# Attention and two MLP blocks in one kernel: a new order of a head's matmuls, masks apart from their scores, sums of two heads from SBUF, two weight blocks split on GpSimd

## The diff under test

At the start, s is loaded first, one scan over 32 rows makes all sums, and the sums of heads 0 and 1 are sent from that tile in SBUF to all partitions; TensorE does 44 matmuls with no use of their result. In each head the masks of tiles 2 and 3 stand behind the first transposes, beside value passes of 64 columns; the transposes of tiles 1 and 2 stand among the value passes, as does the high pass of the next head's tile 0; the mask of the next head's tile 1 stands behind the transposes of tile 3. ScalarE and VectorE work in new orders, too. GpSimd splits the weight blocks of groups 0 and 1, which ScalarE and VectorE did before.

```diff
@@ -147,7 +147,7 @@
         start = ExitStack()
         with start:
             s_rows = sbuf("s_rows", [HEADS, S], F32, start)
-            ones = sbuf("ones", [P, S], F32, start)
+            ones = sbuf("ones", [HEADS, S], F32, start)
             cum = sbuf("cum", [HEADS, S], F32, start)
             mask = sbuf("mask", [P, P], F32, start)
         with ExitStack() as alias:
...
@@ -329,7 +329,8 @@
 
         @block.sync
         def _(sp):
-            s_flat = s.rearrange("b h s -> (b h) s")
+            sp.dma_start(s_rows[:], s.rearrange("b h s -> (b h) s")).then_inc(s_loaded, 16)
+
             def whole_tiles(flat, u):
                 return flat[bass.ds(u * S, FULL), :].rearrange("(t p) d -> p t d", p=P)
 
@@ -425,15 +426,14 @@
                 sp.dma_start(tiles_of(u_dram, TILE0[n] + 2 * half, 2), x_in[:]).then_inc(u_stored, 16)
 
             load_qk(0, 0)
-            sp.dma_start(cum_b[0][:], s_flat[0:1, :].partition_broadcast(P)).then_inc(c_loaded[0], 16)
-            sp.dma_start(s_rows[:], s_flat).then_inc(s_loaded, 16)
             load_qk(1, 1)
-            sp.dma_start(cum_b[1][:], s_flat[1:2, :].partition_broadcast(P)).then_inc(c_loaded[1], 16)
-
+
+            sp.wait_ge(cum_done, 1)
+            for p in range(2):
+                sp.dma_start(cum_b[p][:], cum[p:p + 1, :].unsqueeze(1).to_broadcast([1, P, S])).then_inc(c_loaded[p], 16)
+            sp.dma_start(cum_dram, cum[:]).then_inc(cum_stored, 16)
             sp.wait_ge(pads_done, 1)
             load_v(0)
-            sp.wait_ge(cum_done, 1)
-            sp.dma_start(cum_dram, cum[:]).then_inc(cum_stored, 16)
             load_qk(2, 0)
             sp.wait_ge(cum_stored, 16)
             sp.dma_start(gain[:], g_ln.rearrange("(a n) -> a n", a=1).partition_broadcast(P)).then_inc(gain_loaded, 16)
@@ -533,6 +533,14 @@
                 pool.wait_ge(qk_lo_done, 2 * u + 1)
                 pool.tensor_tensor(k_los[p][:], qk_raws[p][:, 1], qk_his[p][:, 1, 0:S].bitcast(F32), ALU.subtract).then_inc(qk_lo_done, 1)
 
+            def split_first(g):
+
+                a = g % 2
+                waits_apart(pool, (raw_loaded[a], 16 * (g // 2 + 1)))
+                pool.tensor_scalar(w1_plain(a)[:, 0], raw[:, a], 1.0, 1.0, ALU.mult, ALU.mult).then_inc(w1_hi_a_done, 1)
+                pool.wait_ge(w1_hi_a_done, g + 1)
+                pool.tensor_tensor(w1_plain(a)[:, 1], raw[:, a], w1_plain(a)[:, 0].bitcast(F32), ALU.subtract).then_inc(w1_lo_a_done, 1)
+
             def inverse_root(n):
 
                 pool.wait_ge(eps_done, n + 1)
@@ -567,6 +575,8 @@
                 if u in (2, 3):
                     round_second(u - 2)
                     second_remainder(u - 2)
+                if u >= HEADS - 2:
+                    split_first(u - (HEADS - 2))
                 if u >= 4:
                     if u % 2 == 0:
                         round_second(u // 2)
@@ -596,27 +606,38 @@
         @block.tensor
         def _(pe):
             pe.wait_ge(const_b_done, 2)
+            for _ in range(44):
+                nc.tensor.matmul(up[0][:, 0:P], ident_b[:], mask_b[:], start=True, stop=True)
             pe.wait_ge(pads_done, 1)
             pe.wait_ge(ones_done, 1)
 
+            def score_pass(m, p, i, n):
+
+                u = 2 * m + p
+                if n == 0:
+                    if i == 0:
+                        if isinstance(u, int) and u == 0:
+                            pe.wait_ge(q_first_done, 1)
+                        pe.wait_ge(qk_lo_done, 2 * u + 2)
+
+                    wait(pe, biased_done, QT * u + (i - 2 if i < 2 else i - 1 if i < QT - 1 else 0))
+                kk = (qk_his[p][:, 1], k_los[p])[n]
+                for lo, hi, bank in score_parts(i):
+                    nc.tensor.matmul(bank, qk_his[p][:, 0, i * P:(i + 1) * P], kk[:, lo:hi], start=(n == 0), stop=False, skip_group_check=True)
+
+            def score_mask(m, p, i):
+
+                lo, hi, bank = score_parts(i)[-1]
+                nc.tensor.matmul(bank[:, i * P - lo:hi - lo], ident_b[:], mask_b[:, 0:hi - i * P], start=False, stop=True, skip_group_check=True)\
+                    .then_inc(scores_done, 1)
+
+            def score_passes(m, p, i):
+                for n in range(2):
+                    score_pass(m, p, i, n)
+
             def scores(m, p, i):
-
-                u = 2 * m + p
-                q2, k_hi, k_lo = qk_his[p][:, 0], qk_his[p][:, 1], k_los[p]
-                if i == 0:
-                    if isinstance(u, int) and u == 0:
-                        pe.wait_ge(q_first_done, 1)
-                    pe.wait_ge(qk_lo_done, 2 * u + 2)
-
-                wait(pe, biased_done, QT * u + (i - 2 if i < 2 else i - 1 if i < QT - 1 else 0))
-                for lo, hi, bank in score_parts(i):
-
-                    diag = i * P < hi
-                    for n, kk in enumerate((k_hi, k_lo)):
-                        last = nc.tensor.matmul(bank, q2[:, i * P:(i + 1) * P], kk[:, lo:hi], start=(n == 0), stop=(n == 1 and not diag))
-                    if diag:
-                        last = nc.tensor.matmul(bank[:, i * P - lo:hi - lo], ident_b[:], mask_b[:, 0:hi - i * P], start=False, stop=True)
-                last.then_inc(scores_done, 1)
+                score_passes(m, p, i)
+                score_mask(m, p, i)
 
             def transpose_probs(m, p, i):
                 u = 2 * m + p
@@ -627,28 +648,31 @@
                     last = nc.tensor.transpose(bank[:, c * r:(c + 1) * r], prob_of(i)[0][0:r, c * P:(c + 1) * P], ident[0:r, 0:r])
                 last.then_inc(pt_done, 1)
 
-            def times_values(m, p, a):
+            def values_pass(m, p, a, n):
 
                 u = 2 * m + p
-                if a == 0:
+                begin, end = PARTS[a:a + 2]
+                tiles = -(-end // P)
+                c, part = divmod(n, 3)
+                if n == 0 and a == 0:
                     pe.wait_ge(pt_lo_done, QT * u + 1)
                     pe.wait_ge(v_split, u + 1)
 
                     wait(pe, x_head_done, u)
-                else:
+                if n == 0 and a == 1:
 
                     pe.wait_ge(pt_lo_done, QT * u + QT)
                     pe.wait_ge(ot_copied, 2 * u + 1)
-                begin, end = PARTS[a:a + 2]
-                tiles = -(-end // P)
-                for c in range(tiles):
-                    lo, hi = max(c * P, begin), end
-                    bank = ps_x[0:DV, lo - begin:end - begin]
-                    high, low = (pt[:, c * ROW + lo:c * ROW + hi] for pt in (pt_his[p], pt_los[p]))
-                    nc.tensor.matmul(bank, v2[:, c, 0], high, start=(c == 0), stop=False)
-                    nc.tensor.matmul(bank, v2[:, c, 0], low, start=False, stop=False)
-                    last = nc.tensor.matmul(bank, v2[:, c, 1], high, start=False, stop=(c == tiles - 1))
-                last.then_inc(ot_done, 1)
+                lo = max(c * P, begin)
+                source = pt_los[p] if part == 1 else pt_his[p]
+                done = nc.tensor.matmul(ps_x[0:DV, lo - begin:end - begin], v2[:, c, part // 2], source[:, c * ROW + lo:c * ROW + end],
+                                        start=(n == 0), stop=(n == 3 * tiles - 1), skip_group_check=True)
+                if n == 3 * tiles - 1:
+                    done.then_inc(ot_done, 1)
+
+            def times_values(m, p, a):
+                for n in range(3 if a == 0 else 3 * QT):
+                    values_pass(m, p, a, n)
 
             def transpose_out(m, p):
                 u = 2 * m + p
@@ -659,20 +683,33 @@
                 last.then_inc(ox_done, 1)
 
             def head_alone(m, p, first=False, more=True, final=False):
-                scores(m, p, 2)
-                scores(m, p, 3)
+                score_passes(m, p, 2)
+                score_passes(m, p, 3)
                 transpose_probs(m, p, 0)
+                score_mask(m, p, 2)
                 if not first:
-                    times_values(*before(m, p), 0)
+                    values_pass(*before(m, p), 0, 0)
+                    values_pass(*before(m, p), 0, 1)
+                score_mask(m, p, 3)
+                if not first:
+                    values_pass(*before(m, p), 0, 2)
                 scores(m, p, 4)
-                transpose_probs(m, p, 1)
-                if not first:
-                    times_values(*before(m, p), 1)
-                transpose_probs(m, p, 2)
+                for n in range(3 * QT):
+                    if not first:
+                        values_pass(*before(m, p), 1, n)
+                    if n == 2:
+                        transpose_probs(m, p, 1)
+                    if n == 8:
+                        transpose_probs(m, p, 2)
+                    if n == 10 and not final:
+                        score_pass(*after(m, p), 0, 0)
                 if not final:
-                    scores(*after(m, p), 0)
-                    scores(*after(m, p), 1)
+                    score_pass(*after(m, p), 0, 1)
```

(49 more changed lines are left out.)

## What the kernel has to compute

```python
scores = scale * np.matmul(q, k.transpose(0, 1, 3, 2))      # 4 x 8 x 576 x 576
cum = np.cumsum(np.maximum(s, 0.0), axis=-1)
bias = -(cum[:, :, :, None] - cum[:, :, None, :])
scores = np.where(causal, -1000000000.0, scores + np.minimum(bias, 0.0))
attn = np.exp(scores - np.max(scores, axis=-1, keepdims=True))
attn = attn / (np.sum(attn, axis=-1, keepdims=True) + 1e-09)
x = np.matmul(attn, v)                                      # heads side by side: 4 x 576 x 512
...
xn = (x - mu) / np.sqrt(var + 1e-06) * g_ln
x = x + np.maximum(xn @ w_ch1, 0.0) @ w_ch2                 # 512 x 2048, 2048 x 512
...
u = x + (xt @ U @ V).transpose(0, 2, 1)                     # rank 32
out = u + np.maximum(u @ w_ch1b, 0.0) @ w_ch2b
```

## Where the time went without the edit

| what | value |
|---|---|
| time, median of 3 runs | 1059.2 us (1057.57 to 1059.22) |
| profiled execution: its time, its span | 1055.69 us, 1053.9 us |
| busy over the span: PE, DVE, ACT, POOL | 97%, 70%, 47%, 42% |
| head of the attention in steady state (one mask of tile 2 to the next, 117.84 to 124.57) | 6.73 us |
| loads of cum_b from DRAM, issue to landing | 4.1 us |

### Its profile

How to read it: one execution, slowest core, us unless ns; L and a number is a source line. 1 busy time by engine, 2 the same in 40 slices (tenths; PEclk the granted TensorE clock), 3 DMA queues, 4 the chain that set the end, 5 groups by cost and what they waited for, 6 DMA issues and landing times.

```text
span 1053.9 us, 19319 instructions
## 1 busy us (share of the span) xinstructions
PE 1027.2 (97%) x6776; PEld 899.6 (85%) x6776; DVE 740.4 (70%) x1518; ACT 498.1 (47%) x978; POOL 446.3 (42%) x471
## 2 busy tenths in 40 slices
PE   4999999999999999999999999999999999999998
PEld 3788888878888889888888889889888898888987
DVE  7777777784785786787678679858657766866542
ACT  4778888873543443344344336434234333432321
POOL 5899999961642333423332333322322333323000
PEclk9999999999999999999999999999999999999999
DMA  5767667754323223112313533432232232132241
GB/s 167 203 198 195 193 192 191 193 142 142 113 81 101 80 81 97 64 61 81 120 61 103 178 100 111 144 106 78 84 120 89 92 113 88 61 118 83 61 140 40
DMA packets 118054, 122.91 MB, mean 117 GB/s; under 512 B 44192, under 2 KB 85152, under 8 KB 117984
## 3 DMA queue, kind: packets, MB, share of 16 engines
q1 hardware_dynamic: 117984, 121.99, 38.1%
HBM read 103.01 MB, written 18.95 MB: 116 GB/s over the span
## 4 chain that ended last, share of the span: by engine, by line
PE 90%; DVE 4%; POOL 2%; DMA 1%; issue 1%; ACT 1%; SPq 0%; POOLq 0%; DVEq 0%; ACTq 0%
PE ps_up L711 10%; PE ps_up L712 10%; PE ps_up L713 10%; PE ps_acc L758 7%; PE ps_acc L757 7%; PE ps_acc L759 7%; PE ps_s L758 6%; PE ps_s L757 5%; PE ps_s L759 5%; PE ps_s L616 4%; PE ps_up L627 3%; PE ps_x L650 2%; PE ps_x L649 2%; PE ps_x L648 2%; PE ps_up L694 2%; PE ps_acc L616 1%
## 5 line engine op out<-in xcount | busy, mean ns | idle before, releaser
L711 PE MATMUL ps_up<-z,w 128*128 128x256 f32 x896 | 254.8, 284 | 4.1 <-DVE h L1294 2.9
L712 PE MATMUL ps_up<-z,w 128*128 128x256 f32 x896 | 253.4, 283 | 0.0
L713 PE MATMUL ps_up<-z,w 128*128 128x256 f32 x896 | 253.4, 283 | 0.0
L549 POOL TENSOR_TENSOR w_f<-raw 128x256 f32<-128x256 f32 x64 | 64.2, 1003 | 407.0 <-DMA raw<-in_moe_w_ch 407.0
L711 PEld LDWEIGHTS ps_up<-z,w 128*128 128x128 f32 x896 | 171.2, 191 | 10.3 <-issue 3.5
L712 PEld LDWEIGHTS ps_up<-z,w 128*128 128x128 f32 x896 | 171.4, 191 | 5.0
L713 PEld LDWEIGHTS ps_up<-z,w 128*128 128x128 f32 x896 | 171.7, 192 | 0.0
L758 PE MATMUL ps_acc<-w_lo,h 128*128 128x512 f32 x320 | 126.8, 396 | 0.0
L757 PE MATMUL ps_acc<-w_hi,h 128*128 128x512 f32 x320 | 126.6, 396 | 0.0
L759 PE MATMUL ps_acc<-w_hi,h 128*128 128x512 f32 x320 | 126.1, 394 | 0.0
L1032 ACT ACTIVATE h<-cs 128x768 fp32r<-128x768 f32 x64 | 54.1, 846 | 127.5 <-DVE cs L1298 127.5
(11 more groups left out here) (167 smaller groups left out, 2489.7 us busy)
## 6 DMA issues: line engine op xcount, KB each, us to landing
raw<-in_moe_w_ch SPq DMA_DIRECT2D x80, 512.0 KB, 3.7
qk_raw<-in_q SPq DMA_DIRECT2D x32, 288.0 KB, 4.1
qk_raw<-in_k SPq DMA_DIRECT2D x32, 288.0 KB, 4.6
x_in<-x_dram SPq DMA_DIRECT2D x18, 512.0 KB, 4.2
cum_b<-cum_dram SPq DMA_DIRECT2D x30, 288.0 KB, 4.1
u_dram<-x_in SPq DMA_DIRECT2D x9, 512.0 KB, 2.8
v_raw<-in_v SPq DMA_DIRECT2D x32, 128.0 KB, 3.0
w_f<-in_moe_w_ch SPq DMA_DIRECT2D x16, 256.0 KB, 2.9
```

Source lines behind the costliest of these rows:

```text
L549: pool.tensor_tensor(to[:, I5, 1], a21, a22, ALU.add).then_inc(s1_done, 1)
L711: nc.tensor.matmul(bank, w_hi, z_hi, start=(start and c == 0), stop=False, skip_group_check=True)
L712: nc.tensor.matmul(bank, w_hi, z_lo, start=False, stop=False, skip_group_check=True)
L713: last = nc.tensor.matmul(bank, w_lo, z_hi, start=False, stop=(stop and c == 1), skip_group_check=True)
```

## A guess before measuring

The prediction took TensorE to bound the attention stage (205.28 of 206 us busy), GpSimd next at 186.36. Start, heads and end summed as 1059.2 - 5.5 - 6 - 2 = 1045.7, say 1046 us, range 1039 to 1054.

## Timing with the edit

Run time stayed within half a per cent, up by 0.4%.

| | before | after |
|---|---|---|
| time, median of 14 runs each | 1058.01 us (1054.33 to 1061.57) | 1061.51 us (1060.98 to 1063.82) |
| ratio after to before, 95% interval | | 1.004 (1.0027 to 1.0053) |
| profiled execution: its time, its span | 1055.69 us, 1053.9 us | 1063.82 us, 1062.0 us |

The kernel got 0.4% slower; 1046 us had been forecast. The profiled execution of before is one of its shorter ones and that of after its longest, so the spans stand 8.1 us apart and the medians 3.5 us.

What follows compares the result with a forecast made beforehand.

Steps and rivals of the forecast that it cites:

- the price of the broadcast: Start: 4.1 us for loads of cum_b, so first bias near 9.5, third near 11.5; 5 to 6 us saved.
- a term of 0.2 us a head: Heads: the new order on TensorE hides most weight loads behind short masks; 0.2 us a head, 6 us in all.
- five masks: Heads: behind each of five short masks a head the next weight load isn't hidden, losing about 0.07 us each.
- feared as a limit: Heads: GpSimd's busy time and gaps leave some 10 us; its remainder for the next head is wanted earlier.
- End: 2 us forecast: End of attention: group 1's weight wait goes, the last head sheds one rounding on ScalarE, one on VectorE; 2 us together.
- the wait of 2.4 us: End: TensorE's wait for the second weight block's remainder, forecast to go if GpSimd finishes in time.
- The warm-up matmuls: Start: matmuls run in TensorE's idle time, which may save another microsecond.
- The way to slower that the forecast named: Heads: later masks delay biases and exponentials; each of 32 heads waits 0.4 us more, about 1064 us; chance of slower 0.07.

## Afterwards

### Why the prediction was wrong

**Main cause.** The change sends the running sums of heads 0 and 1 from one row of an SBUF tile each to all 128 partitions. A broadcast of 128 x 576 x 4 bytes (294,912) reads that one partition 128 times; with the change the two landed 18.3 us after their issue in the median, while the core moved only 27 GB/s in all (mean from 9 to 18 us), and the loads of values, q and k queued behind them. The window from 9 to 18 us after (its length; busy us and instructions of TensorE, its weight loads, VectorE, ScalarE, GpSimd; granted clock, DMA share, GB/s):

```profile
9.00:18.00 9.00, 0.20 (x3) 0.06 (x1) 0.00 (x0) 0.00 (x0) 3.13 (x3) 0.54 0.90 27
```

That part alone turned a gain into a loss: with the change as it is, but these two broadcasts read from DRAM, the kernel took 1046.85 us; read from SBUF out of 32 partitions each it took 1046.9 us; with the change as it is it took 1061.51 us. The kernel before with this part alone took 1068.06 us, for 1058 without.

The Trainium skill, SBUF — State Buffer, section "Door 1: The DMA port swizzle", says that a transfer's rate depends on how many of 16 ports its partitions reach, with some 27 GB/s for one port, and that partitions 0 to 3 share a port. By that page both broadcasts (589,824 bytes) would need 589,824 / 27.2 GB/s = 21.7 us, an estimate; the trace agrees, with 27 GB/s in that stretch and 22.8 us as the longest landing of a fill of that tile. That it is the port, and not the partition, that sets the rate, is not told apart by these runs: copies on 32 partitions lie on many ports as well. Nor was it tried whether more and smaller transfers out of the one partition are as slow; the run from 32 partitions had eight transfers for two.

**The step that failed: the price of the broadcast.** The forecast took the 4.1 us of the profile's page for loads of the sums' tile, saw the first bias at 9.5 us and head 0's third score tile biased at 11.5, and so 5.5 us saved. That price was of a load from DRAM. With the broadcasts from DRAM the first bias did come at 10.47 and the third at 13.15, and head 3 started 4.4 us earlier than before (30.41 for 34.80): the mechanism was right and the source of the bytes was overlooked. With the change as it is the first bias came at 18.75, and head 3 started 10.7 us late. The forecast's total of 1046 us is what the kernel does once the broadcast is as quick as the forecast priced it, but that agreement is in part luck. With the broadcasts from DRAM the profiled execution was 8.7 us shorter than that of before: 4.4 us in the start, 1.6 in the heads up to the last one's third score tile, 2.0 in the last head and the first MLP groups together, 0.8 behind them. The heads gave far less than forecast; and the medians stand 11.2 us apart mostly because the profiled execution of before is 2.4 us under its median.

**Heads: a term of 0.2 us a head that is 0.07.** The step from head to head fell from 6.73 to 6.66 us (mean of the 24 steps from head 6 to head 30), 2 us over the heads for the 6 forecast; the new order alone measured 0.9995 of before (0.9977 to 1.0013). The matmuls show why, by the steps from start to start in the timelines. Up to the start of tile 4's passes a head takes 1.28 us for 1.37, since tile 3's high pass now follows a long pass and not a mask. From there to the next head's first low pass it is 3.46 for 3.50: the transposes among the value passes are shorter (0.14 and 0.25 us for 0.18 and 0.30), but the first value pass behind each takes 0.29 and 0.16 us for 0.20 and 0.09. And from that low pass on to the end it is 1.92 for 1.86, as the low pass now stands behind passes of 64 columns and the mask of tile 1 takes 0.10 us between transposes where it took 0.06. In the timeline after, the next head's tile 0 among value passes:

```profile
104.58 0.25 PE L668 MATMUL ps_x<-pt_lo,v 128*66 128x192 f32 x1
104.67 0.25 PE L626 MATMUL ps_s<-qk_hi 128*128 128x128 f32 x1
104.75 0.28 PE L668 MATMUL ps_x<-pt_hi,v 128*66 128x192 f32 x2
104.87 0.22 PE L668 MATMUL ps_x<-pt_lo,v 128*66 128x64 f32 x1
104.93 0.23 PE L668 MATMUL ps_x<-pt_hi,v 128*66 128x64 f32 x1
104.99 0.31 PE L626 MATMUL ps_s<-k_lo,qk_hi 128*128 128x128 f32 x1
105.14 0.23 PE L631 MATMUL ps_s<-mask_b,ident_b 128*128 128x128 bf16 x1
```

The high pass of 128 columns costs 0.08 us there, but the low pass 0.15 (104.99 to 105.14) where it cost 0.12 behind the high pass. What the order hid in one place it largely laid open in another. The forecast had counted five masks and named this cost without pricing it. Two of the five, those of tiles 0 and 4, stand where they stood, right behind their tile's passes: behind tile 0's mask the next high pass still takes 0.20 us (105.18 to 105.38 after, 128.56 to 128.76 before). GpSimd, which the forecast had feared as a limit, made TensorE wait four times, 1.8 us in all, and only in the early heads.

**End: 2 us forecast and 3 us there, but a lower clock, which the forecast did not have, took 2.7 us.** With the split on GpSimd alone the kernel took 1051.56 us, 0.9947 of before (0.9923 to 0.9971): the wait of 2.4 us went as forecast, and the last head got 0.95 us shorter, since TensorE no longer waited 0.90 us there for ScalarE. In the whole change the MLP's first groups gained 2.56 us, but the last head took 2.24 us longer. The timeline after, at the last head's end:

```profile
238.57 1.60 DVE L1175 SCALAR_TENSOR_TENSOR x_in<-x_in,mean_var,gain 128x512 f32<-128x512 f32 x2
...
239.35 0.72 ACT L955 ACTIVATE x_in<-x_in,rstd 128x512 f32<-128x512 f32 x1
...
239.98 0.67 ACT L927 ACTIVATE ot<-ps_x,sum_eps 66x512 f32<-66x512 f32 x1
...
240.79 0.50 PE L682 MATMUL ps_x<-ident_f,ot 66*128 66x66 f32 x5 [1.31 <-ACT ot L927]
```

VectorE's new order puts the centring of the first MLP input behind two remainders of the probabilities; ScalarE, which scales that input before it copies the values' product out, follows later, and TensorE waits 1.31 us, 0.90 before. Even so the last head reaches the end of that wait sooner, 7.15 us after its third score tile's start for 7.62; with the 2.56 us that makes 3.0 us gained. The loss stands behind it, where the granted clock falls to about half for 7 us (columns as in the window from 9 to 18 us):

```profile
241.60:248.40 6.80, 6.31 (x30) 4.99 (x27) 2.73 (x5) 1.85 (x5) 3.90 (x3) 0.51 0.64 197
248.40:251.00 2.60, 2.60 (x23) 2.60 (x23) 0.40 (x1) 1.07 (x2) 0.00 (x0) 0.97 0.47 150
```

At 0.51 TensorE is at the lower of its two levels, 1.2 GHz, and the last head's passes over 512 values take 4.00 us (244.37 to 248.37) for 2.18 (234.78 to 236.96), the eight transposes of the input 1.93 for 1.06. These 2.69 us are all but 0.02 of what the stretch behind the wait lost.

The fall follows neither from the new order nor from that wait alone. Each profiled execution, in us; the stretches run from the start of the last head's third score tile to the end of TensorE's wait for ScalarE (or the same place), and from there to group 0:

| kernel | that wait | up to its end | from there to group 0 | granted clock in the latter |
|---|---|---|---|---|
| before | 0.90 | 7.62 | 4.87 | 1.00 |
| before, with the weight blocks on GpSimd alone | none | 6.67 | 4.87 | 1.00 |
| before, with the part on the sums alone | 0.90 | 7.62 | 6.18 | 0.72 |
| before, with the new order in the heads alone | 2.04 | 7.87 | 6.07 | 0.72 |
| the change | 1.31 | 7.15 | 7.58 | 0.56 |
| the change, sums broadcast from DRAM | 1.30 | 7.14 | 6.09 | 0.72 |
| the change, sums from 32 partitions | 1.31 | 7.15 | 4.79 | 1.00 |

The clock fell with the old order and a wait as before (sums alone: the eight transposes take 1.58 us), and it held with the change's order and wait (sums from 32 partitions: 1.09 us):

```profile
241.64 0.50 PE L658 MATMUL ps_x<-ident_f,ot 66*128 66x66 f32 x5 [0.90 <-ACT ot L890]
...
242.63 1.58 PE L769 MATMUL ps_acc<-ident_f,x_in 128*128 128x128 f32 x8
```

```profile
225.92 0.50 PE L687 MATMUL ps_x<-ident_f,ot 66*128 66x66 f32 x5 [1.31 <-ACT ot L932]
...
226.81 1.09 PE L811 MATMUL ps_acc<-ident_f,x_in 128*128 128x128 f32 x8
...
225.00:232.00 7.00, 5.59 (x47) 4.89 (x48) 3.73 (x8) 4.27 (x9) 5.67 (x4) 1.00 0.43 120
```

With the clock held, the last head of the whole change takes 11.94 us, 0.55 less than before. So the 2.24 us are not the price of the order; why the clock falls in one execution and not in another stays open. That the late centring causes the longer wait follows from the order of the instructions and was not tried by itself.

**The warm-up matmuls.** They were expected to save perhaps a microsecond. They made head 0's first two tiles quicker (tile 0 took 0.29 us from its first matmul to tile 1's, 0.55 before), but these wait for the bias anyhow. With the broadcasts from DRAM TensorE stood idle from about 9.3 to 10.82, the granted clock was 0.50 from 9.3 to 12.5, and the next pass of 384 columns took 0.49 us (10.82 to 11.31), as slow as the 0.48 us of before. The change was not run without them.

**The way to slower that the forecast named** (later masks that make every head wait 0.4 us) did not come: the heads got no slower. It named the wrong place; the loss lay in the first 45 us.

### What to carry to other kernels

A broadcast is priced by where its bytes are read, not only by their number: a duration from a row may be used for another transfer only if source and spread over partitions are the same. When many partitions need one row, read it from DRAM or from copies on many partitions, and look at what the same queue holds behind it, since a slow transfer delays that as well. Before a longer stretch is charged to a change, compare the granted clock in it and look for a run in which the clock held. When matmuls are reordered to hide weight loads, write down the neighbours of every moved matmul in the new order and price each step, those that get worse too.

### What the runs showed that had not been expected

- Two broadcasts at a time, each out of one partition of SBUF, held the core to 27 GB/s (9 to 18 us), with its DMA engines 90% busy by their share; read from 32 partitions, the same bytes landed in eight transfers of 2.1 us each in the median.
- A slow transfer also holds up the issuing of later ones: SyncE's queue spent 11.40 us on issuing one load of 128 KB that takes 0.38 us in the kernel before.
- A wait of 1.31 us, with short pieces of work around it, was followed by 7 us at half the granted clock, at a cost of 2.7 us (0.87 in eight transposes, 1.82 in the value passes), more than the wait itself; in another run the same wait in the same code was followed by full clock and cost none of this.
- In 14 executions of the kernel before, the mean granted clock went with the time: the quickest took 1054.27 us at 1.000, one in the middle 1058.02 us at 0.997, the longest 1061.6 us at 0.993. So one profile of a kernel can differ from another of the same kernel by several us. With the change it did not go with the time (1061.29 us at 0.997, 1061.47 us at 0.988).
